# Attention before a mixture of experts: weight loads, casts, routing and normalisation placed elsewhere in their queues

### What does this kernel compute?

```python
def attn(q, k, v, tau):                     # 4 batches, 8 heads, 576 positions, 64 features
    scores = (1 / sqrt(64)) * q @ k.T
    thresh = max(scores, axis=-1) - tau
    scores = where(scores >= thresh, scores, -1e9)
    attn = exp(scores - max(scores))
    return (attn / (sum(attn) + 1e-9)) @ v
...
def moe(x, expert_emb, tau, w1, w2):        # 2304 tokens, 512 features, 8 experts of width 1024
    logits = normalised(x) @ normalised(expert_emb).T / tau
    e = argmax(logits)
    return softmax(logits)[e] * (relu(x @ w1[e]) @ w2[e])
...
def feed_forward(x, w_gate, w_val, w_out):  # width 1536
    return (silu(x @ w_gate) * (x @ w_val)) @ w_out
```

### What was edited?

Four things are placed elsewhere; nothing is computed that was not computed before. The cast halves of chunks 1, 2 and 3 of the first expert's weights move one unit later. The loads of chunks 1 and 2 are issued with pairs 4 and 6 where it was 5 and 7. The operations of the first half's routing, which were in units 46, 48, 54, 55 and 57, are put in units 46 to 58 one or a few at a time, with none in 50. GpSimd, which split both pairs of the next couple and then normalised both pairs of this one, now does split, normalise, turning back for each pair in turn.

```diff
@@ -116,7 +116,7 @@
 COUPLES = PAIRS // 2
 UNITS = COUPLES * PER_COUPLE
 TAILS_AT = 5
-HI_AT = ((6, 9), (12, 15), (21, 24), (29, 30))
+HI_AT = ((6, 9), (13, 16), (22, 25), (30, 31))
 SQUARES_AT = (41, 42, 45, 46, 47, 48, 51, 54, 55)
 EARLY = 46
 RANKS_AT = 47
@@ -169,7 +169,7 @@
 
 
 def pair_of_chunk(c):
-    return (3, 5, 7, 8)[c]
+    return (3, 4, 6, 8)[c]
 
 
 def store_rows(sp, x_rows, x_sb, b, cols, done):
@@ -771,36 +771,43 @@
                     dve.wait_ge(s_const, 21)
                     V.memset(early.onehot_b[:], 0.0).then_inc(s_early, 1)
                     V.tensor_reduce(consts.best[:, 0:TILES], logit[:, 0:TILES, :], AX, ALU.max).then_inc(s_early, 1)
+                elif u == EARLY + 1:
                     dve.wait_ge(s_early, 2)
                     V.tensor_tensor(early.onehot[:], logit[:, 0:TILES, :], along(consts.best[:, 0:TILES], EXPERTS, 2),
                                     ALU.is_ge).then_inc(s_early, 1)
+                elif u == EARLY + 2:
                     dve.wait_ge(s_early, 3)
                     V.tensor_tensor(early.ranked[:], early.onehot[:], along(consts.rank8[:], TILES, 1),
                                     ALU.mult).then_inc(s_early, 1)
-                elif u == EARLY + 2:
+                elif u == EARLY + 3:
                     dve.wait_ge(s_early, 4)
                     V.tensor_reduce(early.picked[:], early.ranked[:], AX, ALU.max).then_inc(s_early, 1)
                     dve.wait_ge(s_early, 5)
                     V.tensor_tensor(own_e, early.ranked[:], along(early.picked[:], EXPERTS, 2),
                                     ALU.is_equal).then_inc(s_early, 1)
-                elif u == EARLY + 8:
+                elif u == EARLY + 5:
                     dve.wait_ge(s_spare, 1)
                     V.tensor_tensor(early.place[:], early.place[:], own_e, ALU.mult).then_inc(s_early, 1)
                     dve.wait_ge(s_early, 7)
                     V.tensor_reduce(early.rank[:], early.place[:], AX, ALU.add).then_inc(s_early, 1)
+                elif u == EARLY + 6:
                     dve.wait_ge(s_early, 8)
                     V.tensor_scalar(q, early.rank[:], -63.5, 1.0 / 128, ALU.add, ALU.mult).then_inc(s_early, 1)
+                elif u == EARLY + 7:
                     dve.wait_ge(s_early, 9)
                     V.tensor_scalar(q, q, ROUND, -ROUND, ALU.add, ALU.add).then_inc(s_early, 1)
+                elif u == EARLY + 8:
                     dve.wait_ge(s_early, 10)
                     V.scalar_tensor_tensor(early.row[:], q, -128.0, early.rank[:], ALU.mult, ALU.add).then_inc(s_early, 1)
+                elif u == EARLY + 9:
                     rows_of(0, 11)
-                elif u == EARLY + 9:
+                elif u == EARLY + 10:
                     rows_of(1, 12)
                     V.scalar_tensor_tensor(pre, q, 0.0, rest, ALU.is_equal, ALU.mult).then_inc(s_early, 1)
                 elif u == EARLY + 11:
                     rows_of(2, 14)
                     V.tensor_tensor(rest, rest, pre, ALU.subtract).then_inc(s_early, 1)
+                elif u == EARLY + 12:
                     dve.wait_ge(s_early, 16)
                     V.tensor_tensor(q, q, rest, ALU.subtract).then_inc(s_early, 1)
                     V.tensor_tensor(early.pre_token_b[:, :, 0:1].rearrange("p t o -> p (t o)"), pre, consts.row_hi[:, 0:TILES],
@@ -1008,20 +1015,21 @@
             split(1, 1)
             consts.fill(nc, pool, s_const)
             for j in range(COUPLES):
-                for p in range(2 * j + 2, min(2 * j + 4, PAIRS)):
-                    scale_keys(p, 0)
-                    scale_keys(p, 1)
-                    split(p, 0)
-                    split(p, 1)
+                for p in range(2 * j + 2, 2 * j + 4):
+                    if p < PAIRS:
+                        scale_keys(p, 0)
+                        scale_keys(p, 1)
+                        split(p, 0)
+                        split(p, 1)
                     if p == FIRST_ROWS_AT:
                         first_rows()
-                if j == COUPLES - 1:
-                    for n in range(KC):
-                        rows_lo(n)
-                for p in range(2 * j, min(2 * j + 2, PAIRS - 1)):
-                    normalise(p)
-                    if p + 2 < PAIRS:
-                        turning_back(p + 2)
+                    if p == PAIRS:
+                        for n in range(KC):
+                            rows_lo(n)
+                    if p < PAIRS + 1:
+                        normalise(p - 2)
+                    if p < PAIRS:
+                        turning_back(p)
                 if j < CHUNKS:
                     weights_lo(j)
             for u in range(LAST_PAIR_FROM, UNITS):
```

### Where does the old version spend its time?

One profiled execution on the slowest core, in us unless ns is written; L12 is line 12 of the kernel. 1 busy time (PEld: TensorE's weight loads), 2 busy tenths in 40 slices (PEclk: granted clock), 3 DMA queues, 4 the chain that ended last, 5 costly groups with the idle time before them and its releaser, 6 DMA issues.

```text
span 1041.4 us, 19756 instructions
## 1 busy us (share of the span) xinstructions
PE 1019.4 (98%) x6893; PEld 915.5 (88%) x6894; DVE 529.5 (51%) x1009; ACT 469.9 (45%) x844; POOL 322.2 (31%) x367
## 2 busy tenths in 40 slices
PE   8998999998999999999999999999999999999998
PEld 7987999898887878888888999999999999999997
DVE  7777787888767735555344453223223223223222
ACT  7877787887776625544434332212212212212212
POOL 7998787977623212212111000100100100100101
PEclk9999999999999999999999999999999999999999
DMA  5435335423324646655342330100100100100000
GB/s 198 145 124 173 126 103 178 169 75 115 126 70 158 246 149 211 211 201 193 104 178 77 108 111 1 61 1 1 61 2 0 60 0 0 60 0 1 31 1 31
DMA packets 39004, 100.48 MB, mean 96 GB/s; under 512 B 3272, under 2 KB 5960, under 8 KB 38928
## 3 DMA queue, kind: packets, MB, share of 16 engines
q1 hardware_dynamic: 32864, 78.13, 21.7%
q0 software_dynamic: 5904, 21.26, 6.0%
q10 hardware_dynamic: 160, 0.08, 0.0%
HBM read 84.50 MB, written 14.95 MB: 96 GB/s over the span
## 4 chain that ended last, share of the span: by engine, by line
PE 83%; POOL 7%; DMA 3%; DVE 3%; issue 2%; ACT 1%; ACTq 1%; DVEq 0%; SPq 0%; POOLq 0%
PE hb L1552 14%; PE hp L1570 10%; PE hp L1500 9%; PE yp L1522 9%; PE gp L1552 7%; PE vp L1552 7%; PE scores L481 6%; PE xb L1570 5%; PE scores L397 5%; PE scores L515 5%; POOL qt L911 1%; POOL kt_lo L915 1%; PE hb L1515 1%; POOL k_raw L892 1%; PE scores L419 1%
## 5 line engine op out<-in xcount | busy, mean ns | idle before, releaser
L1475 POOL DMA_INDIRECT out<-stage,out_row x18 | 17.6, 978 | 398.0 <-ACT stage L1772 394.6
L692 DVE TENSOR_REDUCE neg_max<-scores 128x1 f32<-128x576 f32 x144 | 107.1, 750 | 37.9 <-PE scores L481 37.0
L708 DVE SCALAR_TENSOR_TENSOR expo<-scores,thresh,expo 128x576 f32<-128x576 f32 x144 | 112.0, 816 | 19.2 <-ACT expo L564 12.7
L564 ACT ACTIVATE expo<-scores,neg_max 128x576 f32<-128x576 f32 x144 | 104.6, 744 | 20.4 <-DVE neg_max L692 19.2
L576 ACT ACTIVATE prob_t<-scores 128x512 f32<-128x512 f32 (+1 forms) x144 | 94.0, 653 | 38.6 <-PE scores L515 19.0
L481 PE MATMUL scores<-kt_hi,qt 128*128 128x288 f32 x320 | 105.0, 344 | 0.3 <-POOL kt_lo L915 0.3
L515 PE MATMUL scores<-ident,expo 128*128 128x128 f32 x648 | 95.9, 276 | 9.5 <-DVE expo L708 9.5
L1552 PE MATMUL hb<-f_xt_hi,w_hi 128*128 128x384 f32 x288 | 97.4, 338 | 0.0
L1552 PE MATMUL hb<-f_xt_hi,w_lo 128*128 128x384 f32 x288 | 96.6, 335 | 0.0
L1552 PE MATMUL hb<-f_xt_lo,w_hi 128*128 128x384 f32 x288 | 96.5, 335 | 0.0
L481 PE MATMUL scores<-kt_lo,qt 128*128 128x288 f32 x320 | 90.9, 300 | 0.0
(11 more groups left out here) (335 smaller groups left out, 2495.2 us busy)
## 6 DMA issues: line engine op xcount, KB each, us to landing
stage<-in_moe_w SPq DMA_DIRECT2D x18, 1024.0 KB, 6.5
stage_more<-in_moe_w SPq DMA_DIRECT2D x14, 1024.0 KB, 7.8
v_in<-in_v SPq DMA_DIRECT2D x16, 640.0 KB, 3.8
q_raw<-in_q SPq DMA_DIRECT2D x30, 320.0 KB, 5.0
k_raw<-in_k SPq DMA_DIRECT2D x32, 288.0 KB, 4.4
ys<-y_out POOLq DMA_DIRECT2D x21, 256.5 KB, 3.3
stage<-in_moe_w_val SPq DMA_DIRECT2D x3, 1024.0 KB, 5.1
rows<-ys POOLq DMA_DIRECT2D x3, 769.5 KB, 4.6
```

The costliest lines, as they stand in the source:

```text
L564: nc.scalar.activation(expo[:, u % 2, SEQ * slot:SEQ * (slot + 1)], tile_scores(scores, g), ACT.Exp, bias=neg_max[:, g % 4, 0:1]).then_inc ...
L692: V.tensor_reduce(neg_max[:, g % 4, 0:1], tile_scores(scores, g), AX, ALU.max, negate=True).then_inc(s_max, 1)
L708: V.scalar_tensor_tensor(probs, tile_scores(scores, g), thresh[:, g % 4:g % 4 + 1], probs, ALU.is_ge, ALU.mult, accum_out=sums[:, p % 2, r ...
```

### How long did it take before?

| | |
|---|---|
| median of 3 runs | 1046.02 us (1044.74 to 1049.68) |
| the profiled execution's own time | 1042.99 us |
| span of the profiled execution | 1041.4 us |
| TensorE matmul busy (PE) | 1019.4 us, 98% |
| VectorE busy (DVE) | 529.5 us, 51% |
| ScalarE busy (ACT) | 469.9 us, 45% |
| GpSimd busy (POOL) | 322.2 us, 31% |

### Faster or slower?

New time over old: 0.985, so faster.

The kernel after takes 1030.03 us (median, 1029.76 to 1031.42), the kernel before in the same rounds 1044.85 us. The ratio is 0.985, with a 95% interval of 0.984 to 0.987: 14.8 us less.

The account below looks back on a forecast made before the run. The prediction took TensorE to bound the attention stage, so that only its gaps and lowered clock could be won: 14 us at most, counted as 10. From 1046.0 us it gave 1036.5 us, 1031 to 1043 eight times in ten.

Parts of the forecast that it names:

- The pace: Attention stage: TensorE sets the pace, so at most its short gaps and the clock they cost can be won.
- The weight chunks, counted at 6.3 us: TensorE gaps behind late weight loads and ScalarE's casts: 3.1 + 1.8 us, and about 1.4 for the smaller load wait.
- The wait for `back`, counted at 4.1 us: Gap from 280 to 300 us, `back` written only after pair 15's split: 2.3 us plus 1.8 us of clock.
- The rival that was named: GpSimd's later second split misses its unit by 2 us in each of seven couples: 1050 us; chance of slower 0.04.
- The routing, counted at 3.6 us: Gap of 2.6 us from 220 to 240 us, six routing operations in one unit, and about 1 us of another gap.
- The sum of the terms: Whole attention stage: weight chunks, routing and `back` gaps with their clock losses together give 14 us at most.
- cut to 10 us: Whole gain: of 14 us at most, 10 counted, because some gaps will stay or move.
- The other two terms: The weight chunks (3.1 + 1.8 and about 1.4 us) and the wait for `back` (2.3 + 1.8 us).
- the starting value: Time of the kernel before from which the forecast subtracted its gain: 1046.0 us.

### Why was the prediction wrong, though it named the right gaps?

The prediction gave 1036.5 us, with a range of 1031 to 1043; the measured time was 1030.03 us, 14.8 us below the kernel before.

**The main cause of the outcome.** TensorE sets the pace of the attention stage, and it stood still in a few short gaps because another engine's queue held back one operation. The change closes nearly all of these gaps and with them the drops of TensorE's clock behind them. In the two traces TensorE's waits for the masked tile fall by 7.0 us and its wait for `back` by 2.3 us, and the work lost to a lowered clock after the first 10 us falls from 3.4 us (1.7 us behind each of two gaps) to nothing: 12.7 us together, where the steps between the tails give 12.9. By parts, in medians: the earlier loads and later casts alone took 6.1 us off the kernel before (1044.45 to 1038.32 us), the spread routing alone 4.9 us (to 1039.60 us), and GpSimd's new order 3.6 us on top of both (1033.60 us without it, 1030.03 us with it). Together that is 14.6 us of the 14.8 measured.

**The pace: right.** The forecast said that only gaps of TensorE and the clock behind them could be won. The busy times of VectorE, ScalarE and GpSimd were the same before and after (529.5 and 529.6, 469.9 and 469.9, 322.2 and 321.7 us), and TensorE's wait for the masked tile between 20 and 312 us fell from 8.4 to 1.4 us.

**The weight chunks, counted at 6.3 us: right.** In the two traces the two stretches with the casts of chunks 1 and 2 are 6.3 us shorter, and the two moves alone gave 6.1 us. The forecast said that both moves, the load a pair earlier and the cast a unit later, give more than the wait. In the whole change the later casts added nothing to the earlier loads: with the old casts put back the kernel took 1030.01 us, and with the old loads put back 1038.10 us. Whether later casts alone would have closed these gaps in the kernel before was not run.

**The wait for `back`, counted at 4.1 us: right.** It was the last gap, 2.3 us, and a clock that averaged 0.91 in the 20 us around it. With GpSimd's old order put back in the kernel after, it took 3.6 us more, with a wait of 2.5 us for `back`. The rival that was named, a second split of each couple that comes too late, was not there: in the kernel after TensorE's only wait for a split from 20 to 312 us is 1.7 us at 26 us, for pair 1.

**The routing, counted at 3.6 us: the mechanism was right and the size too small.** Alone the spread took 4.9 us off; with early loads in place, it took 4.7 us (1038.32 to 1033.60 us). The forecast counted the gaps (2.6 and about 1 us) but no clock, since in the profiled execution of the kernel before the clock stayed at 1.00 behind them. In the kernel that had only the loads and casts moved, the same gap (2.64 us, 2.65 before) was followed by a drop to half clock, and that couple took 40.1 us where the profiled execution of the kernel before had 38.7: 1.4 us more. With the routing spread on top of that, the steps to couples 5 and 6 fall from 36.7 and 40.1 us to 35.8 and 36.5 in the two traces: 4.5 us, of which 1.7 us is the drop, and this is nearly the 4.7 us of the medians. Nor was the profiled execution of the kernel before a typical one. The mean granted clock of its executions shows how much the drops vary: 0.998 in those that took 1040.2 to 1040.8 us, 0.995 in those that took 1043.3 to 1046.5 us, and 0.993 in those from 1046.1 to 1048.0 us. The profiled one had 0.996 and 1042.99 us, below the median of 1044.85. In the six timed executions of the kernel after it was 0.999 or 1.000, and the times lie within 1.7 us. So one drop more than the profiled execution had, 1.7 us, would account for most of the difference between 14.8 us in the medians and 12.7 in the two traces. Behind which gap the other executions had it is not shown, as they left no trace; it can have been the routing's or the first chunk's.

**Why the routing had gaps at all.** The forecast put the larger one down to six operations in one unit and saw that one of them took 1.13 us, but not why. Two small operations of VectorE that take 0.17 us each while GpSimd pauses took 1.12 us in the kernel before and 1.35 us in the kernel after when they ran beside one of GpSimd's splits (the lines stand in the last section). Spread out, most of the routing finds room in VectorE's idle time. The larger gap that is left, 0.71 us at 217 us, follows such a stretched operation of 1.35 us.

**The step that failed.** The sum of the terms was 14 us, called "at most", and then cut to 10 us because "some gaps will stay or move". Both halves of this failed. The cut rested on no row: of the gaps only 1.2 us of the routing's stayed (0.71 and 0.50 us, in other units than before), and the measured 14.8 us is the whole sum and more. And the sum was no ceiling: it had nothing in it for a low clock behind the routing's gaps, and the routing, counted at 3.6 us, gave 4.7 to 4.9 us. The other two terms were a little too large (6.3 us for 6.1, 4.1 for 3.6). Without the cut the forecast would have been 1046.0 - 14 = 1032.0 us, 2 us above the measurement: 0.8 us from the sum and 1.2 us from the starting value, since the kernel before took 1044.85 us over its six runs. The range ended at 1031, only 1 us below the full sum. (The 1036.5 us that the forecast gave is also 0.5 us above its own 1046.0 - 10.)

**What the forecast did not see.** It treated the parts as independent but for one thing, a late second split. They are not: GpSimd's new order alone makes the kernel 8.9 us slower (1053.38 against 1044.45 us). GpSimd then normalises pairs 0 and 2 before it splits pairs 3 and 5, SyncE issues the chunks only behind the keys that wait for these splits, and ScalarE waits 7.6 and 8.9 us for chunks that it waited 1.8 and 3.5 us for before. TensorE's gaps there grow to 7.2 and 8.5 us. The earlier loads take the chunks out of that dependence: issued behind the splits of pairs 2 and 4 they start at 43.5 and 78.7 us, 21 us before their casts at 64.4 and 100.1 us, where such a load takes some 8 us. Had the change left the loads where they were, the forecast would have been far off: with the old loads put back the kernel took 8.1 us more. That GpSimd's new order came in the same change as the earlier loads was the forecast's luck. With GpSimd's new order and late loads, the later casts save 9.8 us over the first two couples.

### What carries over to other kernels?

Where one engine is busy 98% of the time, list its waits of over a microsecond one by one, add to each the granted clock behind it, and follow each back through the queues to the instruction that stood in front; if the change removes the instruction from there, count the gap whole, with no discount by feeling, and where the profile shows no drop of the clock behind a gap of over 2 us, allow for one that other executions have. Then ask of each engine whose order changes which waits of the DMA-issuing queue hang on its progress: moving work ahead of a release can delay a load that no one linked to it, and then the load must be moved with it, or its use put later. Compare the profiled execution's own time with the median before you subtract a span: here it was 1.9 us below the median, about the worth of one drop of the clock.

### What did the runs show of the hardware?

Behind gaps of TensorE of 2.2 us (in the kernel with GpSimd's order alone, at 217 us) and more the granted clock fell from full (2.4 GHz) to half (1.2 GHz), and, behind gaps up to 3.1 us, stayed there for some 3 us. In the kernel before the two stretches from 104 to 108 us, behind the gap of 3.1 us, show 0.57 each, that is 0.43 of 4 us, 1.7 us, of work lost.

```profile
102.00:104.00 2.00, 0.73 (x7) 0.73 (x7) 1.61 (x5) 1.78 (x5) 1.71 (x2) 1.00 0.00 0
104.00:106.00 2.00, 2.00 (x12) 1.99 (x11) 0.69 (x2) 1.40 (x3) 0.03 (x1) 0.57 0.03 8
106.00:108.00 2.00, 2.00 (x19) 1.67 (x19) 1.86 (x5) 0.74 (x1) 1.91 (x3) 0.57 0.00 0
108.00:110.00 2.00, 2.00 (x24) 1.83 (x21) 1.20 (x3) 1.09 (x3) 1.92 (x2) 1.00 0.00 0
```

Whether a gap brings such a drop differs from one execution to the next: the gap at the routing's unit brought one in one trace (2.64 us) and none in another (2.65 us). A kernel with such gaps also scatters: the kernel before from 1040.2 to 1048.0 us in one set of 21 executions, the kernel after from 1029.8 to 1031.4 us in six.

The Trainium skill, page "TensorE: Matmul & The Clock Gate", section "Part 1: The HAM clock gate (the "warmup" mystery)", says that the clock of TensorE knows only two states, 1.2 and 2.4 GHz, and that values between are no state of their own; the traces agree, as a stretch of 2 us lies at 0.50 or 1.00 but for those in which it changes (0.57, 0.70, 0.95). The same section says of the rise of the clock after a start that its moment varies from run to run, with when the first matmul falls. It speaks of the rise and not of the fall; that the same gap brings a drop in one trace and none in another is in line with it, but no run here shows the reason.

Small operations of VectorE were stretched while GpSimd ran a split of keys or queries. In the kernel before (start us, us, instruction), `e_place` started in the short pause between two of GpSimd's operations, and `e_q` ran beside the second of them and ended with it:

```profile
233.33 0.17 DVE L788 TENSOR_TENSOR e_place<-e_place,e_onehot_b 128x72 f32<-128x72 f32 x1
233.80 1.12 DVE L792 TENSOR_SCALAR e_q<-e_rank 128x9 f32<-128x9 f32 x1
...
233.47 1.42 POOL L915 TENSOR_TENSOR kt_lo<-k_raw,kt_hi 128x576 fp32r<-128x576 f32 x1
```

In the kernel after it is the other way round: `e_place` ran beside GpSimd's operation, and `e_q` when GpSimd was idle.

```profile
213.94 1.35 DVE L790 TENSOR_TENSOR e_place<-e_place,e_onehot_b 128x72 f32<-128x72 f32 x1
218.65 0.17 DVE L795 TENSOR_SCALAR e_q<-e_rank 128x9 f32<-128x9 f32 x1
...
213.63 1.56 POOL L918 TENSOR_TENSOR qt<-q_raw,qt 64x640 fp32r<-64x640 f32 x1
```

No run was made to test this, and the large operations of VectorE (0.75 and 0.82 us) keep their length beside GpSimd's.
